# Regrouping the second-product blocks among the first products in the second feed-forward layer

**Trace summary.** The page is one execution under the profiler, slowest core; times in us unless marked ns, Lnnn a source line. Parts: engine busy times, 40 slices in busy tenths (PEclk is TensorE's granted clock), DMA queues, the critical chain, the costliest instruction groups (busy, mean ns, idle before and its releaser), DMA issues.

```text
span 1105.9 us, 24207 instructions
## 1 busy us (share of the span) xinstructions
PE 1093.5 (99%) x9363; PEld 1030.6 (93%) x9363; DVE 778.6 (70%) x1354; ACT 630.5 (57%) x1379; POOL 310.3 (28%) x336
## 2 busy tenths in 40 slices
PE   7999999999999999999999999999999999999997
PEld 6999999999999999999999999899999998999996
DVE  4665665645656555554226999999999999989996
ACT  4323343333343333342326878878887887887975
POOL 2991754726728257360500001001100000000000
PEclk9999999999999999999999999999999999999999
DMA  7562475654655626450397555445445435435333
GB/s 271 182 212 95 137 233 163 194 191 115 224 184 171 226 92 210 156 156 1 87 402 272 197 169 185 158 158 190 148 156 216 134 128 202 135 128 190 133 115 96
DMA packets 113138, 188.30 MB, mean 170 GB/s; under 512 B 23552, under 2 KB 54400, under 8 KB 112000
## 3 DMA queue, kind: packets, MB, share of 16 engines
q1 hardware_dynamic: 113024, 186.75, 50.1%
HBM read 135.33 MB, written 51.38 MB: 169 GB/s over the span
## 4 chain that ended last, share of the span: by engine, by line
PE 95%; DVE 2%; DMA 1%; ACT 1%; issue 1%; SPq 0%; DVEq 0%; ACTq 0%
PE psum L795 8%; PE psum L797 8%; PE psum L796 8%; PE psum L821 8%; PE psum L822 8%; PE psum L777 8%; PE psum L779 8%; PE psum L778 8%; PE psum L823 8%; PE psum L856 7%; PE psum L855 7%; PE psum L854 7%; PE psum L739 1%; PE psum L703 1%; DMA grp<-groups_in 1%
## 5 line engine op out<-in xcount | busy, mean ns | idle before, releaser
L856 PE MATMUL psum<-x,w 128*128 128x256 f32 x672 | 190.0, 283 | 0.0
L855 PE MATMUL psum<-x,w 128*128 128x256 f32 x672 | 189.9, 283 | 0.0
L854 PE MATMUL psum<-x,w 128*128 128x256 f32 x672 | 189.3, 282 | 0.1
L1359 DVE TENSOR_TENSOR leaky<-psum,scaled 128x384 f32<-128x384 f32 x128 | 71.0, 555 | 165.7 <-ACT scaled L1032 162.5
L1032 ACT ACTIVATE scaled<-psum 128x384 f32<-128x384 f32 x128 | 63.7, 497 | 212.9 <-PE psum L779 209.1
L795 PE MATMUL psum<-g_hi,w 128*128 128x384 f32 x508 | 172.7, 340 | 0.0
L796 PE MATMUL psum<-g_lo,w 128*128 128x384 f32 x508 | 169.8, 334 | 0.0
L797 PE MATMUL psum<-g_hi,w 128*128 128x384 f32 x508 | 169.7, 334 | 0.0
L777 PE MATMUL psum<-x_hi,w 128*128 128x384 f32 x504 | 168.4, 334 | 0.1
L779 PE MATMUL psum<-x_hi,w 128*128 128x384 f32 x504 | 168.5, 334 | 0.0
L778 PE MATMUL psum<-x_lo,w 128*128 128x384 f32 x504 | 168.3, 334 | 0.0
(11 more groups left out here) (130 smaller groups left out, 2310.2 us busy)
## 6 DMA issues: line engine op xcount, KB each, us to landing
w<-w_out_scratch SPq DMA_DIRECT2D x192, 256.0 KB, 2.9
x<-x_in_scratch SPq DMA_DIRECT2D x42, 512.0 KB, 5.7
grp<-groups_in SPq DMA_DIRECT2D x23, 768.0 KB, 5.4
raw<-weights_in SPq DMA_DIRECT2D x64, 256.0 KB, 3.1
w<-w_in_scratch SPq DMA_DIRECT2D x8, 1792.0 KB, 14.3
grp<-groups_in SPq DMA_DIRECT2D x23, 512.0 KB, 6.0
x_in_scratch<-y_parts SPq DMA_DIRECT2D x28, 384.0 KB, 3.6
x_in_scratch<-y_parts SPq DMA_DIRECT2D x28, 256.0 KB, 2.7
```

The costliest lines, as they stand in the source:

```text
L854: nc.tensor.matmul(to, hi, high, start=(i == P1 and k == 0), stop=False, skip_group_check=True)
L855: nc.tensor.matmul(to, hi, low, start=False, stop=False, skip_group_check=True)
L856: last = nc.tensor.matmul(to, lo, high, start=False, stop=(k == 1), skip_group_check=True)
```

**Old kernel.**

| | before |
|---|---|
| median of 3 runs | 1108.63 us (1107.16 to 1109.0) |
| profiled execution, its own time | 1107.73 us |
| its span in the trace | 1105.9 us |
| granted TensorE clock, mean | 0.998 |
| PE busy | 1093.5 us (99%) |
| DVE busy | 778.6 us (70%) |
| ACT busy | 630.5 us (57%) |
| from 680 to 780 us (second layer): PE, DVE, ACT busy | 100.00, 92.51, 83.33 us |
| from 1080 to 1106 us (the end): PE, DVE, ACT busy | 20.20, 16.66, 13.40 us |

**Reference program.**

```python
def _moe2_ref(x, w_in, w_out, a, b) -> np.ndarray:     # x 3072 x 512, d_ff 2048
    h = x @ w_in
    h2 = h * h
    h3 = h2 * h
    P = a[0] + a[1] * h + a[2] * h2 + a[3] * h3
    Q = 1.0 + np.abs(b[0]) * np.abs(h) + np.abs(b[1]) * h2
    g = P / (Q + 1e-06)
    return (g @ w_out).astype(np.float32)
```

**Patch.** A step's eight blocks, in their old order, are dealt out in other counts after P1, after P2, after P5 and after P3. Before, all steps had 2, 1, 3, 2. Now plain steps have 4, 0, 4, 0: all four blocks of one unit after P1, all four of the other after P5, and P6, P2, P7, P5 in one stretch. Steps 0 and 1 and the step of every tile's change (n % 8 == 2) keep 2, 1, 3, 2. The last step (n = 47) has 1, 1, 2, 4. The waits stand where they stood, ahead of P6, P7 and P4.

```diff
+                if n == STEPS_B - 1:
+                    counts = (1, 1, 2, 4)
+                elif n < 2 or n % PAIRS == 2:
+                    counts = (2, 1, 3, 2)
+                else:
+                    counts = (4, 0, 4, 0)
+                places = iter([(2 * n + i // OUT_BLOCKS, i % OUT_BLOCKS) for i in range(2 * OUT_BLOCKS)])
+
+                def blocks(count):
+                    for h, j in itertools.islice(places, count):
+                        gemm2_block(h, j)
+
                 product(n, P1)
-                gemm2_block(2 * n, 0)
-                gemm2_block(2 * n, 1)
+                blocks(counts[0])
                 pe.wait_ge(u2_seeded, n + 1)
                 product(n, P6)
                 product(n, P2)
-                gemm2_block(2 * n, 2)
+                blocks(counts[1])
                 pe.wait_ge(u2_ready, n + 1)
                 product(n, P7)
                 product(n, P5)
-                gemm2_block(2 * n, 3)
-                gemm2_block(2 * n + 1, 0)
-                gemm2_block(2 * n + 1, 1)
+                blocks(counts[2])
                 pe.wait_ge(c22_ready, n + 1)
                 product(n, P4)
                 product(n, P3)
-                gemm2_block(2 * n + 1, 2)
-                gemm2_block(2 * n + 1, 3)
+                blocks(counts[3])
```

More of the change, by code:

```diff
@@ L1 @@
 import contextlib
+import itertools
 import numpy as np
```

**Predicted.** The prediction took TensorE to bound the kernel; its terms -1 + 1 + 5 + 0.5 were summed to about +5 us and shaded to +4, giving 1112.3 us, range 1108 to 1116.5.

**After the run.** The edit hardly moved the run time (+0.32%).

| | before | changed |
|---|---|---|
| median of 10 runs | 1107.03 us (1106.06 to 1109.0) | 1110.47 us (1109.01 to 1111.82) |
| ratio | | 1.0032, 95% interval 1.0024 to 1.0041 |
| span in the trace, granted clock | 1105.9 us, 0.998 | 1108.3 us, 0.997 |
| second layer in the trace | 517.2 us | 520.3 us |

The change made the kernel 3.4 us slower, 0.3%, which is small but clear of the spread of the runs. The second layer is measured here from the start of the first `seed_u2` to the start of the last matmul (583.87 to 1101.10 us before, 583.05 to 1103.39 us after), since the first layer, which is not touched, ends at slightly other times from run to run. It took 3.1 us more.

The account below looks back on a forecast made before the run.

Parts of the forecast that it names:

- TensorE sets the pace: Where the change acts, TensorE is the limit: busy 100 of 100 us, VectorE 92.5, ScalarE 83.3.
- Fewer switches gain 1 us at most: In 39 plain steps, switching between the two kinds of matmul costs next to nothing, so fewer switches gain at most 1 us.
- Stalls of up to 0.05 us before P7 in plain steps: In plain steps P7 follows P2 at once and may wait for `keep_u2`, up to 2 us in all; 1 us in the sum.
- Two stalls of 0.5 us at each of five tile changes: At steps 10 to 42, P6 waits about 0.5 us for `seed_u2`, P7 another 0.5 for `keep_u2`: 5 us in all.
- The sum behind the first stall: At tile changes, ScalarE 1.4 us late against some 0.7 us in hand plus 0.19 idle: P6 stalls about 0.5 us.
- The last step loses 0.5 us: At the kernel's end VectorE is late too and the last step can't catch up: +0.5 us.
- ScalarE might catch up: A late ScalarE can catch up in its 1.76 us of idle, so about +5 was shaded to +4.
- The way to the other side: Long runs of equal matmuls pack 0.1 us a step tighter, tile-change stalls stay small: 1105.5 us; chance of faster 0.1.
- the three outcomes named: Chances for the whole kernel's time: faster 0.1, same 0.27, slower 0.63.

**Why the prediction was right.**

**The main cause.** In plain steps, P4 and P3 now come at the step's end, two blocks (1.4 us) later than before. ScalarE's work on the new units begins when P4 is done, so ScalarE and VectorE run later against TensorE. A plain step hides this, because its P6 is 1.4 us later too. The step of a tile's change kept the old counts, with P6 after two blocks, so there TensorE waited for two copies that ScalarE makes out of PSUM: 0.44 us before P6 (for `seed_u2`) and 0.43 us before P7 (for `keep_u2`). The five steps of a tile's change grew by 4.3 us in all. When only the step ahead of each tile's change got its P4 back early, with the tile's change and its output copies as they were, TensorE's waits there vanished and the kernel took 1106.34 us in place of 1110.47, against 1106.66 us for the kernel before in runs taken with it. So the lateness brought in from the step before is shown to be the cause, and not the tile's change alone.

**TensorE sets the pace: right.** It never waited between 600 and 1070 us before the change, and the waits that came in there show in the time.

**Fewer switches gain 1 us at most: right in kind, slightly more in size.** The copy `seed_u2` starts at 707.05 us in step 12 and at 770.33 in step 18 before, at 707.97 and 771.06 after. Six steps took 63.28 us before and 63.09 after, 0.03 us less for each step; over all 39 plain steps the mean went from 10.547 to 10.514 us, 1.3 us in all. It comes from the blocks: from the start of one of their matmuls to the next start are 0.2308 us on average before and 0.2289 after, 24 times in a step, 0.05 us; the products gave 0.01 of it back. Why was not tested.

**Stalls of up to 0.05 us before P7 in plain steps: close to nothing.** P6 and P2 run before P7, and the copy of P6's result ended 0.15 us ahead of P7's first matmul, but only 0.05 us ahead of its weight load, which came 0.02 us late for it. About 0.01 us a step was lost, 0.3 us in 39 steps, and it is part of the 10.514 us above. The prediction gave 1 us for this.

**Two stalls of 0.5 us at each of five tile changes: right in kind, a little too large.** Together 0.85 us a step, 4.3 us in all, not 5. The sum behind the first stall had one reading wrong: it took P6's weights to load 0.12 us ahead of the matmul. Behind a block the load stands 0.23 us ahead (802.93 us, P6 at 803.16, in the step of the earlier trace rows), so ScalarE had 0.6 us in hand, not 0.7, and the prediction's own sum would have given a stall of 0.6 us. That they are two separate costs was shown by moving ScalarE's first output copy from ahead of the `keep_u2` copy to behind it: the wait before P7 went, the one before P6 stayed, and the kernel took 1108.51 us (part of the gain came back as waits before P4). The first comes from lateness alone, the second from lateness and an output copy in front.

**The last step loses 0.5 us: wrong in size, it lost 0.1.** From its first matmul to the last one of the kernel TensorE took 25.83 us before and 25.94 after. The step does have the longest wait of all, 0.9 us before P6, but with its old counts put back the stretch took 26.20 us and the kernel 1111.2 us, no less. That wait is paid out of TensorE's later waits for VectorE's last units, which were 1.3 us before, and with the old counts, and 0.4 us in the changed kernel. Only the delay brought in from earlier steps reaches the end.

**The sum, and where luck helped.** +4.3 at the tile changes, -1.3 in plain steps and +0.1 at the end make 3.1 us; the second layer took 3.1 us more in the trace and the kernel 3.4 us more by the medians. The prediction's terms, -1 + 1 + 5 + 0.5, make 5.5 us and not "about 5", so they were 2.4 us too high: 1.3 in plain steps, 0.7 at the tile changes, 0.4 at the end. It then took 1.5 us off, because ScalarE might catch up in its 1.76 us of idle time, and that brought the forecast near for a wrong reason: luck. That idle time is itself the wait for P4 and stands before the late work, so ScalarE can't use it to catch up. A kernel whose plain steps had 2, 1, 5, 0 (P4 late as in the change, P6 early as before) shows it: ScalarE idled 2.18 us a step and still held TensorE up by 0.4 us in 33 of the 39 plain steps, and one run took 1122.89 us. The forecast of 1112.3 us lay 3.7 us above the 1108.63 us then known for the kernel before; with more runs that kernel stands at 1107.03 us, which is 1.6 of the 1.8 us by which 1112.3 missed 1110.47.

**The way to the other side** (long runs packing 0.1 us a step tighter, with small stalls) failed on both parts: the gain was 0.03 us a step, and the stalls came nearly as forecast. Its direction wasn't absurd, for with the stalls gone (P4 early again in the step ahead of each tile's change) the second layer took 516.5 us against 517.2 before; that gain of 0.8 us is smaller than the medians can tell from nothing (ratio 0.9997, 0.9987 to 1.0007). The likeliest of the three outcomes named, slower (0.63), is the one that came, by 0.3%.

**What to carry to other kernels.**

When two engines hand work back and forth, a reordering on the busy one shifts the phase of the other. Ask not only whether each new pattern holds by itself, but what lateness each step hands to the next, and look first at the steps that keep the old pattern: that is where a uniform shift becomes a stall. The cure here was to bring the producer forward in the one step ahead of the exception, which won back the whole loss (3.9 us of the second layer).

Idle time on a helper engine is slack only if it lies after the thing that is late; idle time spent waiting for the producer is part of the loop, as the 2.18 us here were. The Trainium skill ("Perfetto Trace Analysis", section "Optimization Strategy") says to find the gaps on the engine that limits and the semaphore behind each. The traces here agree: ten gaps at five steps, on two copies. But each gap pointed to the copy that ended last, and the cause lay one step earlier, in a matmul that had moved.

**What the runs showed of the hardware.**

A short wait of TensorE costs more than its idle time shows. At P6 of the first tile's change the view named 0.17 us of idle time, while the starts of the matmuls had slipped by 0.44 us. Of this, 0.34 us was the late start and 0.10 us came after it: the second matmul followed after 0.22 us, not 0.12. The timeline of weight loads shows where this belongs, changed kernel first, then before:

```profile
685.66 0.19 PEld L824 LDWEIGHTS psum<-w,g_lo 128*128 128x128 f32 x1
686.44 0.19 PEld L855 LDWEIGHTS psum<-x,w 128*128 128x128 f32 x1 [0.60 <-ACT psum L1101]
```

```profile
686.92 0.19 PEld L854 LDWEIGHTS psum<-x,w 128*128 128x128 f32 x1
```

Before, P6's weights were loaded from 686.92 on, 0.22 us ahead of the matmul at 687.14. After the wait, load (686.44) and matmul (686.45) are recorded together, so the wait held the load back as well. The load stands 0.05 us behind the end of the copy (686.39), and so it does in the plain steps, where the copy ended 0.15 us ahead of P7's matmul and the load still came 0.02 us late. To cost nothing here, a copy had to be done before the weight load's turn: 0.22 us ahead of the matmul behind a block, 0.12 us behind another product. The Trainium skill ("TensorE: Matmul & The Clock Gate", section "Architectural detail: the array is 16× 32×32, not 1× 128×128") says that TensorE's queue can pull weight loads ahead of matmuls in flight. The undisturbed trace shows such a lead; here no load ran ahead of its wait.
